# A routed two-layer kernel: the ruler of the gather in PSUM, three half items of low parts on VectorE, and the second unit's columns by a transposing transfer

**Profiler page.** How to read it: one execution, slowest core, us unless ns; L and a number is a source line. 1 busy time by engine, 2 the same in 40 slices (tenths; PEclk the granted TensorE clock), 3 DMA queues, 4 the chain that set the end, 5 groups by cost and what they waited for, 6 DMA issues and landing times.

```text
span 604.1 us, 14325 instructions
## 1 busy us (share of the span) xinstructions
PE 557.6 (92%) x5880; PEld 454.2 (75%) x5892; DVE 407.2 (67%) x718; ACT 343.8 (57%) x585; POOL 396.6 (66%) x245
## 2 busy tenths in 40 slices
PE   2889999999999948699999999879999999999995
PEld 0356777677666638699999999758888888888884
DVE  7878877878777488244444444887987688955551
ACT  1356556556565624185666567767675658565442
POOL 6289898898998947979999799504333423243323
PEclk9999999999999978799999999999999999999999
DMA  8967856768549905998767688990000100001001
GB/s 226 259 138 190 211 115 172 173 159 205 124 81 274 392 22 194 178 314 295 278 234 283 223 306 296 323 359 3 2 1 1 71 0 1 1 24 47 0 1 69
DMA packets 60016, 94.34 MB, mean 156 GB/s; under 512 B 30448, under 2 KB 35120, under 8 KB 59056
## 3 DMA queue, kind: packets, MB, share of 16 engines
q1 hardware_dynamic: 58004, 87.10, 49.5%
q0 software_dynamic: 1920, 6.31, 2.7%
q10 hardware_dynamic: 28, 0.02, 0.0%
HBM read 76.98 MB, written 6.30 MB: 138 GB/s over the span
## 4 chain that ended last, share of the span: by engine, by line
PE 70%; POOL 16%; DVE 6%; issue 3%; ACT 3%; DMA 0%; ACTq 0%; POOLq 0%; DVEq 0%
PE psum L912 11%; PE psum L904 10%; POOL probs_lo L1708 7%; PE psum L946 5%; PE psum L947 5%; PE psum L855 4%; PE psum L856 4%; PE psum L857 4%; PE psum L828 4%; PE psum L829 4%; PE psum L830 4%; PE psum L648 3%; PE psum L634 3%; PE psum L649 2%; PE psum L668 2%
## 5 line engine op out<-in xcount | busy, mean ns | idle before, releaser
L1806 POOL TENSOR_TENSOR s_rest<-gv,s_high 128x512 fp32r<-128x512 f32 x36 | 54.4, 1511 | 143.2 <-ACT s_high L1227 143.1
L1708 POOL TENSOR_TENSOR probs_lo<-probs 128x768 bf16<-128x768 f32 x80 | 118.5, 1496 | 30.7 <-ACT probs L1059 30.4
L1730 POOL TENSOR_TENSOR low<-ring 128x2048 bf16<-128x2048 f32 x37 | 132.0, 3599 | 9.1 <-DMA ring<-in_moe_w 9.1
L1059 ACT ACTIVATE probs<-psum 128x384 f32<-128x384 f32 x192 | 92.6, 489 | 67.0 <-PE psum L649 64.4
L1309 DVE TENSOR_REDUCE psum<-psum 128x1 f32<-128x768 f32 x96 | 88.6, 960 | 14.3 <-PE psum L634 13.8
L904 PE MATMUL psum<-cols_high,parts 128*128 128x512 f32 x288 | 78.1, 395 | 4.0 <-DVE gv L1647 2.9
L1087 ACT ACTIVATE hT<-psum 128x512 bf16<-128x512 f32 x80 | 47.4, 598 | 52.6 <-PE psum L830 52.6
L1512 DVE SCALAR_TENSOR_TENSOR hT<-psum,hT 128x512 bf16<-128x512 f32 x80 | 53.7, 689 | 30.5 <-ACT hT L1087 29.5
L855 PE MATMUL psum<-hT,ring 128*128 128x0 bf16 x320 | 67.8, 236 | 2.7 <-DVE hT L1512 1.4
L856 PE MATMUL psum<-hT,ring 128*128 128x0 bf16 x320 | 67.8, 235 | 0.0
L857 PE MATMUL psum<-hT,low 128*128 128x0 bf16 x320 | 67.8, 235 | 0.0
(11 more groups left out here) (224 smaller groups left out, 1454.5 us busy)
## 6 DMA issues: line engine op xcount, KB each, us to landing
ring<-in_moe_w SPq DMA_DIRECT2D x20, 2048.0 KB, 8.7
pair_in<-in_qk SPq DMA_DIRECT2D x7, 1152.0 KB, 6.1
head<-in_qk SPq DMA_DIRECT2D x16, 384.0 KB
head<-in_qk SPq DMA_DIRECT2D x32, 192.0 KB, 5.6
head<-pair_in SPq DMA_DIRECT2D x32, 192.0 KB, 3.2
value<-in_v SPq DMA_DIRECT2D x16, 192.0 KB, 6.2
ring<-in_moe_w_gate SPq DMA_DIRECT2D x4, 768.0 KB, 10.4
ring<-in_moe_w_val SPq DMA_DIRECT2D x4, 768.0 KB, 11.0
```

Of the source, the lines that this page charges most:

```text
L1059: nc.scalar.activation(probs[h % 2][:, t, half * HALF:(half + 1) * HALF], bank(ST_BANK + n % 2)[:, 0:HALF], ACT.Exp, scale=SCALE).then_inc ...
L1708: G.tensor_tensor(probs_lo[par][:, t, :], probs[par][:, t, :], probs_up[par][:, t, :], ALU.subtract)\
L1730: G.tensor_tensor(half_of(lower, k, side), half_of(whole, k, side), half_of(high, k, side), ALU.subtract)\
```

**Old kernel.**

- time, median of 3 runs: 606.9 us (606.61 to 607.77)
- profiled execution: time, span: 605.88 us, 604.1 us
- granted clock of TensorE, mean: 0.981
- TensorE matmul, weight load busy: 557.6 us (92%), 454.2 us (75%)
- VectorE, ScalarE, GpSimd busy: 407.2 us (67%), 343.8 us (57%), 396.6 us (66%)
- chain that ended last, by engine: PE 70%, POOL 16%, DVE 6%, issue 3%, ACT 3%

**Task.**

```python
x = attention_by_buckets(q, k, v, proj)        # 16 heads, 768 tokens, 64 wide -> 1536 tokens x 512
logits = x @ moe_w_gate                        # 8 experts
expert = argmax(logits, axis=1)
gate_w = softmax(logits)[expert]
for e in range(8):
    mask = expert == e
    h = maximum(x[mask] @ moe_w1[e], 0)        # 512 -> 1024
    out[mask] = gate_w[mask, None] * (h @ moe_w2[e])   # 1024 -> 512
xn = out / sqrt(mean(out * out) + 1e-6) * rms_g
g = xn @ w_gate
result = (silu(g) * (xn @ w_val)) @ w_out      # 512 -> 1536 -> 512
```

**Patch.** The ruler goes through ScalarE into the last PSUM bank, and VectorE reads it there for the hits; the gather takes seven banks with each hit and the eighth after all of them. VectorE subtracts the low parts of the second half of item 0 and of both halves of item 1, ahead of the table; GpSimd begins with item 2, when the table is there. The table's loop over the two spare units becomes operations on both at once. The second unit's window is brought by a transposing transfer of its 512 rows, which begin at a value that VectorE writes, ahead of the three transfers that bring `xT`; ScalarE no longer copies it. The third unit's copying is moved from behind blocks 1, 3 and 5 to blocks 3, 5 and 6.

```diff
-STAGE_AT = [1, 3, 5]
+STAGE_AT = [3, 5, 6]
...
@@ SyncE
+            sp.wait_ge(second_start, 1)
+            begin = sp.value_load(table[0:1, T_SECOND:T_SECOND + 1], min_val=0, max_val=WMAX)
+            sp.wait_ge(ruler_ready, 1)
             sp.wait_ge(scattered, 16 * TT)
             parts = xs.bitcast(BF16)
+            sp.dma_start_transpose(window[1][:, :, :, :].rearrange("p a j c -> p (a j) c"), parts[bass.ds(begin, WMAX), 0:2 * DM])\
+                .then_inc(brought, 16)
             for c in range(ROUNDS):
...
@@ TensorE
-                for m in range(KD):
+                for m in range(T_BANK):
                     last = gather(m, t)
                     if t == TT - 1:
                         last.then_inc(gathered, 1)
-            for m in range(KD, 2 * KD):
-                for t in range(TT):
-                    last = gather(m, t)
-                last.then_inc(gathered, 1)
+            for t in range(TT):
+                last = gather(T_BANK, t)
+            last.then_inc(gathered, 1)
...
-                    if u:
-                        pe.wait_ge(staged[u % 2], (u + 1) // 2)
+                    if u == 1:
+                        pe.wait_ge(brought, 16)
+                    elif u:
+                        pe.wait_ge(staged[u % 2], u // 2)
...
-                elif f % (KF // 2) == 0:
-                    pe.wait_ge(w_split, 2 * k + f // (KF // 2))
+                elif u == 0 and f == KF // 2:
+                    pe.wait_ge(early_low, 1)
+                elif u and f % (KF // 2) == 0:
+                    pe.wait_ge(w_split, 2 * k - 3 + f // (KF // 2))
...
@@ ScalarE
+            act.wait_ge(ruler_in, 16)
+            act.wait_ge(vsum_ready, NH)
+            copy(bank(T_BANK), columns[:, :]).then_inc(ruler_ready, 1)
...
-            stage(1, slice(0, 2 * KD))
...
@@ VectorE
-            dve.wait_ge(ruler_in, 16)
+            dve.wait_ge(ruler_ready, 1)
             for t in range(TT):
-                V.tensor_scalar(one_hot[:, t, :], columns[:, :], posf[:, t:t + 1], None, ALU.is_equal).then_inc(one_hot_ready, 1)
+                V.tensor_scalar(one_hot[:, t, :], bank(T_BANK), posf[:, t:t + 1], None, ALU.is_equal).then_inc(one_hot_ready, 1)
+            V.tensor_scalar(table[0:1, T_SECOND:T_SECOND + 1], count[0:1, 0:1], float(WMAX), None, ALU.min).then_inc(second_start, 1)
+
+            def early(k, side):
...
+                V.tensor_tensor(lower[:, :, cols], whole[:, :, cols], high[:, :, cols], ALU.subtract).then_inc(early_low, 1)
+
+            early(0, 1)
+            early(1, 0)
+            early(1, 1)
             own.link(V.memset(tabf[:, :], 0.0))
...
@@ GpSimd
-            split_half(0, 1)
-            for k in range(1, 2 * BLOCKS):
+            pool.wait_ge(table_ready, 1)
+            for k in range(2, 2 * BLOCKS):
```

More of the change, by code:

```diff
@@ L137 @@
 DVE_TILE = 3
-T_START, T_COUNT, T_EXPERT = 0, 12, 24
+T_START, T_COUNT, T_EXPERT, T_SECOND = 0, 12, 24, 30
 def hash_slot(p):
@@ L178, in build @@
     with ctx:
-        xs = nc.dram_tensor("sorted_x", (NTOK, RW), F32, kind="Internal").ap()
+        xs = nc.dram_tensor("sorted_x", (NTOK + WMAX, RW), F32, kind="Internal").ap()
         cst = sb("cst", [P, C_W], F32)
@@ L271, in build @@
         kept = sb("kept", [P, 1], F32, at)
-        found = [sb(f"found{i}", [P, 1], F32, at) for i in range(OVER)]
+        found = sb("found", [P, OVER], F32, at)
+        order = sb("order", [P, OVER, E], F32, at)
+        chosen2, part2 = (sb(name, [P, OVER, E], F32, at) for name in ("chosen2", "part2"))
         assert at[0] <= nc.sbuf_usable_end
@@ L383, in build @@
         ruler_in = sem("ruler_in")
+        ruler_ready = sem("ruler_ready")
         one_hot_ready = sem("one_hot_ready")
@@ L396, in build @@
         w_split = sem("w_split")
+        early_low = sem("early_low")
         first_parts = sem("first_parts")
@@ L402, in build @@
         wo_rest = sem("wo_rest")
+        brought = sem("brought")
+        second_start = sem("second_start")
         staged = [sem(f"staged_{x}") for x in ("even", "odd")]
@@ L586, in _ @@
                         load_output(u, u)
-            sp.dma_start(gi[:, :, :], xs.rearrange("(t p) c -> p t c", p=P)[:, :, DM:DM + 2],
+            sp.dma_start(gi[:, :, :], xs[0:NTOK, :].rearrange("(t p) c -> p t c", p=P)[:, :, DM:DM + 2],
                          allow_slow_non_contiguous=True).then_inc(gate_in, 16)
@@ L592, in _ @@
                 if n == 1:
-                    sp.wait_ge(staged[(BLOCKS - 1) % 2], BLOCKS // 2)
+                    sp.wait_ge(staged[(BLOCKS - 1) % 2], (BLOCKS - 1) // 2)
                     sp.dma_start(wo[:, :, :], w_out.rearrange("(j p) n -> p j n", p=P)).then_inc(wo_loaded, 16)
@@ L841, in outputs @@
                             pe.wait_ge(last_low_dve, c - KD // 2 + 1)
+                    elif u == 0 and c % (KD // 2) == 0:
+                        pe.wait_ge(early_low, 2 + c // (KD // 2))
                     elif c % (KD // 2) == 0:
-                        pe.wait_ge(w_split, 2 * k + c // (KD // 2))
+                        pe.wait_ge(w_split, 2 * k - 3 + c // (KD // 2))
                     if u:
@@ L1097, in stage @@
                 if lo == 0:
-                    for c in range(2 if u == 1 else ROUNDS):
+                    for c in range(ROUNDS):
                         act.wait_ge(columns_in[c], 16)
-                    if u > 1:
-                        act.wait_ge(h_ready, KF * (u - 1))
+                    act.wait_ge(h_ready, KF * (u - 1))
                 rows = xT[:, bass.ds(starts[u], 2 * KD * NTOK - NTOK + WMAX)]
@@ L1407, in _ @@
             V.memset(xT[:, 2 * KD * NTOK:2 * KD * NTOK + WMAX], 0.0)
-            V.memset(psum[:, U_BANK:T_BANK + 1, 0:HALF], 0.0)
+            V.memset(bank(U_BANK)[:, 0:HALF], 0.0)
             own.link(V.reduce_sum(L[:, T:TT, :].rearrange("p t e -> p (t e)"),
@@ L1469, in _ @@
             V.tensor_copy(pos[:, :], posf[:, :]).then_inc(pos_ready, 1)
-            dve.wait_ge(ruler_in, 16)
+            dve.wait_ge(ruler_ready, 1)
             for t in range(TT):
-                V.tensor_scalar(one_hot[:, t, :], columns[:, :], posf[:, t:t + 1], None, ALU.is_equal).then_inc(one_hot_ready, 1)
+                V.tensor_scalar(one_hot[:, t, :], bank(T_BANK), posf[:, t:t + 1], None, ALU.is_equal).then_inc(one_hot_ready, 1)
+            V.tensor_scalar(table[0:1, T_SECOND:T_SECOND + 1], count[0:1, 0:1], float(WMAX), None, ALU.min).then_inc(second_start, 1)
+            def early(k, side):
+                rows = KF if k else KD
+                whole, high, lower = (x.rearrange("p (j n) -> p j n", j=rows)
+                                      for x in (ring[k][:, :], upper[k][:, :, 1], low[k][:, :]))
+                wide = ITEM // rows // 2
+                cols = slice(side * wide, (side + 1) * wide)
+                dve.wait_ge(w_loaded[k], 16)
+                V.tensor_tensor(lower[:, :, cols], whole[:, :, cols], high[:, :, cols], ALU.subtract).then_inc(early_low, 1)
+            early(0, 1)
+            early(1, 0)
+            early(1, 1)
             own.link(V.memset(tabf[:, :], 0.0))
+            for n in range(OVER):
+                own.link(V.memset(order[:, n, :], float(n)))
             own.link(V.tensor_scalar(kept[:, :], extra_end[:, E - 1:E], -1.0, float(NTOK), ALU.mult, ALU.add))
@@ L1483, in _ @@
                                             ALU.mult, ALU.add))
[L1484 to L1504, removed]
@@ new lines, in _ @@
+            each = [P, OVER, E]
+            start, width, wide, expert = (tabf[:, c:c + OVER] for c in (T_START + E, T_COUNT + E, T_COUNT + BLOCKS, T_EXPERT))
+            own.link(V.tensor_tensor(part2[:, :, :], row(unit_first[:, :], each), order[:, :, :], ALU.is_le))
+            own.link(V.tensor_tensor(chosen2[:, :, :], row(unit_end[:, :], each), order[:, :, :], ALU.is_gt))
+            own.link(V.tensor_tensor(chosen2[:, :, :], chosen2[:, :, :], part2[:, :, :], ALU.mult))
+            own.link(V.reduce_sum(found[:, :], chosen2[:, :, :], AX.X))
@@ new lines, in _ @@
+            own.link(V.scalar_tensor_tensor(part2[:, :, :], order[:, :, :], -float(WMAX), row(spill[:, :], each), ALU.mult, ALU.add))
+            own.link(V.tensor_tensor(part2[:, :, :], part2[:, :, :], chosen2[:, :, :], ALU.mult))
+            own.link(V.reduce_sum(width, part2[:, :, :], AX.X))
+            own.link(V.tensor_scalar(width, width, float(WMAX), float(WMIN), ALU.min, ALU.max))
+            own.link(V.tensor_scalar(wide, width, float(WIDE), None, ALU.max))
+            own.link(V.scalar_tensor_tensor(part2[:, :, :], order[:, :, :], float(WMAX), row(spill_at[:, :], each), ALU.mult, ALU.add))
@@ new lines, in _ @@
+            own.link(V.tensor_tensor(part2[:, :, :], part2[:, :, :], chosen2[:, :, :], ALU.mult))
+            own.link(V.reduce_sum(start, part2[:, :, :], AX.X))
+            own.link(V.tensor_scalar(start, start, kept[:, 0:1], float(NTOK), ALU.add, ALU.add))
```

(8 more changed lines are left out.)

**Forecast.** The start of the first unit's last four blocks, set by VectorE's chain, was taken to bound the kernel: 606.9 + 0.8 = 607.7 us, between 604.8 and 610.6; chances 0.25 faster, 0.33 the same, 0.42 slower.

**Effect.** The kernel now needs 1.3% more time.

The kernel after the change takes 614.84 us (614.24 to 615.57, 4 runs) against 606.83 us before (4 runs): ratio 1.0127, 95% interval 1.0108 to 1.0145, so 8.0 us slower.

The account below looks back on a forecast made before the run.

Parts of the forecast that it names:

- the later transfers start one transposing transfer later: Transfers queued behind the new transposing transfer: start some 4.7 us later, by 14.01 for three, at no cost.
- the lead that the weights have: Margin of the weights' transfers, said to cover the later start of some 4.7 us.
- contention in the other direction: VectorE's early subtractions: GpSimd's descriptors might slow them, adding up to 3 us.
- a term that the sum put at nothing: ScalarE's copying: the second unit's, removed, lies behind a full TensorE, worth nothing; the third unit's later copying got no term.
- VectorE's chain: Before the fifth block: hits, three subtractions, table, then first pass (0.7 us) to free a PSUM bank; block near 246.1.
- hits: VectorE, ahead of the subtractions: 12 hits from PSUM take about 7.3 us instead of 4.86, ending at 232.3.
- the three subtractions: VectorE, between hits and table: three half items at about 2.25 us each, 6.8 us, ending at 239.2.
- table: VectorE, after the subtractions: some 46 small operations become about 32, 6.0 us instead of 8.83, ending at 245.3.
- the 0.8 forecast: First unit's fifth block: starts near 246.1 instead of 245.30, 0.8 us later.
- strongest counter-case: First unit: first four blocks start later, pause shortens, clock holds; next four take 4.2 us instead of 5.8; time 606.1 us.

**Why the prediction was wrong.**

**Main cause of the measured outcome.** The three subtractions that the change puts on VectorE during the scatters held up GpSimd's seventh scatter: it took 6.68 us instead of 0.96. All columns came back later for it. With the three replaced by a maximum over single elements, which takes VectorE the same time (6.65 us) but reads one operand from SBUF where a subtraction reads two, every scatter but the first took 0.96 us and the kernel 608.75 us, a ratio of 1.0019 to the kernel before instead of 1.0127: about 6 of the 8 us are this. That the second operand is the reason is argued, not shown, as the replacement is also another kind of operation and reads no float32. The Trainium skill, "SBUF — State Buffer", section "Who interferes with whom", states that a VectorE instruction with two SBUF inputs contends with a GpSimd instruction that reads SBUF, over ports that the two share under an exclusive lock. The trace agrees, with 5.7 us of waiting for a scatter whose positions lie in SBUF. The same section infers that such a subtraction does not stall the making of descriptors. Here three of them did hold a transfer that GpSimd issues; whether it waited for its positions or for its descriptors, the trace does not tell.

**The step that failed** was the sentence that the later transfers start one transposing transfer later, some 4.7 us, within the lead that the weights have. It was wrong twice. The transfers that bring the columns back began 9.94 us later: the one transposing transfer ahead of them took 4.39 us, near the forecast, but the scatters before them were taken as untouched, and that was about 5.5 us. The prediction looked for contention in the other direction, GpSimd slowing the subtractions, which did not come about. And the lead that counted was not the weights': the third unit's copy waits for all columns. Before, TensorE waited 0.18 us for that copy; after, 5.01 us, with 2.69 us more for the slow clock behind it. Of the 5.01 us, ScalarE waited 3.13 for the columns. The other 1.88 belong, by the trace, to a term that the sum put at nothing: the change has this copying begin two blocks later, and with the scatters at their pace, where ScalarE did not wait for the columns at all, a pause of 1.77 us was left.

**What held.** VectorE's chain does set the fifth block. Its terms were near: hits 7.99 us for the 7.3 forecast, the three subtractions 6.67 for 6.8, table 6.5 us for 6.0. The fifth block started at 247.21, 1.9 us later than before and not the 0.8 forecast; 0.29 us of it came from the stage before. The first unit's outputs were 1.16 us late, and that this lies near 0.8 is partly luck: the shorter pause, 4.28 us for 4.64, gave back some of the clock.

**The way out that was named.** The prediction gave as its strongest counter-case that the first four blocks, started later, would shorten TensorE's pause and keep the clock. In the kernel after it did not come about: VectorE's later table kept the pause at 4.28 us. With the early subtractions and the extra transfer both undone it did: the pause was 1.19 us, the next four blocks ran at full clock in 4.1 us, and the kernel took 605.47 us, a ratio of 0.9975. The clock had more to give than the counter-case had it: the 5.8 us that it took for the four blocks before hold 42 of their 48 matmuls, and all 48 took 6.53 us. So the remaining part of the change, the ruler in PSUM with its gather in one pass and the shorter table, is a gain of 1.6 us; the trace shows the gain as the clock's, but the ruler and the table were not run apart.

**The extra transfer.** With the early subtractions alone undone the kernel took 609.3 us, a ratio of 1.0041, and TensorE still paused 3.19 us before the third unit: 1.31 us of it ScalarE waited for the columns, behind the second unit's transfer, and the rest came with the later copying. With the transfer alone undone, and the third unit's copying moved back, the kernel took 612.0 us, a ratio of 1.0073: the scatter was still held, for 6.69 us, and the second unit came late instead, after a pause of 3.36 us. Neither undoing gets back to the kernel before. The later copying was not undone by itself.

**What to carry to other kernels.**

Before work is moved to VectorE beside GpSimd, look at what GpSimd does in that stretch and who waits for it: here subtractions that read two operands from SBUF held a scatter for as long as the row of them lasted. When a transfer is put ahead of others in a queue, look for the consumer of the last one, and read its wait before, not the lead of some other stream. When a copy is moved behind later work, check that it still ends before its consumer is ready, even if its input comes in time. Four pauses of TensorE (3.36, 4.28, 4.64 and 5.01 us) cost here a further 1.6 to 2.7 us each in clock; four others (1.19, 1.77, 3.19 and 3.30 us) cost nothing more, so that starting earlier work later was a gain.

**What the runs showed of the hardware.**

- A scatter held by VectorE was not let through between three operations that followed each other without a gap: it ended 0.84 us after the third, not after the first, and takes 0.96 us when nothing holds it. With the second unit's copy back on ScalarE the same was seen again (6.69 us, ended 0.83 us after the third).
- A reduction over single elements of the same 128x2048 shape and the same time (6.65 us for three) did not hold the scatters at all.
- With the hits read from SBUF the first three scatters took 1.20 to 1.22 us; with the hits read from PSUM the second and the third took 0.96 us. The hits themselves took 7.99 us from PSUM and 4.86 us from SBUF.
- Behind pauses of 3.36, 4.64 and 5.01 us of TensorE the clock was granted at 0.51, 0.57 and 0.51 in the next 5.7 to 5.8 us; behind pauses of 1.19, 1.77, 3.19 and 3.30 us it stayed at 1.00.
